# Decay recurrence of an attention + two MoE layers kernel: log cap by a ScalarE relu, ungated level scans, angles in radians, keys scaled on GpSimd

### Which function is being tuned?

```python
def _attn_ref(q, k, v, a_re, a_im):              # (4, 8, 768, 48) each
    mag = np.sqrt(a_re * a_re + a_im * a_im)
    scale = np.minimum(mag, 0.999) / (mag + 1e-06)
    a_re_n, a_im_n = (a_re * scale, a_im * scale)
    for t in range(S):
        ar, ai = (a_re_n[:, :, t, :, None], a_im_n[:, :, t, :, None])
        new_re = ar * S_re - ai * S_im
        new_im = ar * S_im + ai * S_re
        kv = np.einsum('bhd,bhe->bhde', k[:, :, t], v[:, :, t])
        S_re, S_im = (new_re + kv, new_im)
        y[:, :, t] = np.einsum('bhd,bhde->bhe', q[:, :, t], S_re)
...
def reference(**kwargs):
    attn_out = _attn_ref(**attn_kwargs)
    x = attn_out.transpose(0, 2, 1, 3).reshape(B * S, H * D)
    x = _moe_ref(x=x, **moe_kwargs)              # 8 experts, 384 -> 1024 -> 384, full ones closed
    return _moe2_ref(x=x, **moe2_kwargs)         # skip test, one expert a row
```

### Which lines change?

Three parts. (1) The capped half logarithm min(0.5 ln(mag^2), ln 0.999) becomes a relu of its shortfall below the cap, made by ScalarE right after the logarithm (`halves_` on VectorE goes); the correction term is added inside the level scan as its second operand, one scan of 128 per tile without a gate, twelve a chunk in place of two of 780 (`log_steps` on GpSimd goes). (2) The angles stay in radians: ScalarE's copy scaled by 1/2pi goes, and VectorE scales when it rounds (now to int32) and reduces. (3) GpSimd multiplies the keys by their decays, in its program before and between the sine packs; VectorE keeps the queries. The squares of the imaginary parts go to another buffer, and ScalarE's table sets are preloaded by name, with one for both logarithm and exponential.

```diff
...
         half_pi = sb("half_pi", [P, 1], F32)
+        cap_log = sb("cap_log", [P, 1], F32)
+        cap_inverse = sb("cap_inverse", [P, 1], F32)
         split_sb = sb("split_sb", [P, (H // 2) * XW], F32)
...
         gate = at(HALF // P * RUN, BF16)
+        turns = sn.bitcast(I32)
...
+        def im_squared(n):
+            return t1 if n == 0 else keys[1] if n == 1 else en
+
         def pair(b, i):
...
             link(pool.memset(by_run(gate)[:, :, 0:2], 0.0))
+            link(pool.memset(cap_log[:, :], LN_CAP))
+            link(pool.memset(cap_inverse[:, :], 1.0 / 0.999))
             pool.memset(half_pi[:, :], math.pi / 2).then_inc(ev("constants"), 1)
...
                 pool.wait_ge(ev("carried"), 2 * (n - 1) + g + 1)
-                pool.tensor_tensor(half(mg, g), half(mg, g), half(t1, g), ALU.add).then_inc(ev("mag2"), 1)
-
-            def log_steps(n, g):
-
-                pool.wait_ge(ev("tangent"), 2 * n + 2)
-                pool.wait_ge(ev("halved"), 2 * n + g + 1)
-                pool.wait_ge(ev("corrections"), 2 * n + g + 1)
-                pool.tensor_tensor(in_run(t2, g), in_run(t2, g), by_tile(t1, g), ALU.subtract).then_inc(ev("log_steps"), 1)
+                pool.tensor_tensor(half(mg, g), half(mg, g), half(im_squared(n), g), ALU.add).then_inc(ev("mag2"), 1)
...
+            def scaled_keys(n, g):
+
+                pool.wait_ge(ev(f"qk_in{g}"), 32 * (n + 1))
+                pool.wait_ge(ev("decayed"), 2 * (2 * n + g) + 2)
+                pool.tensor_tensor(half(kn, g), half(kn, g), half(en, g), ALU.mult).then_inc(ev("keys_scaled"), 1)
+
             for n in range(NC):
...
                         magnitude(n + 1, g)
-                for g in range(2):
-                    for a in (1, 3):
-                        pack_sines(n, g, a)
-                if n + 1 < NC:
-                    for g in range(2):
-                        log_steps(n + 1, g)
+                scaled_keys(n, 0)
+                pack_sines(n, 0, 1)
+                scaled_keys(n, 1)
+                pack_sines(n, 0, 3)
+                for a in (1, 3):
+                    pack_sines(n, 1, a)
...
                     act.wait_ge(ev(f"decays_in{g}"), 32 * (n + 1))
-                    act.wait_ge(ev("halved"), 2 * (n - 1) + g + 1)
-                    act.wait_ge(ev("log_steps"), 2 * (n - 1) + g + 1)
+                    if n >= 2:
+                        act.wait_ge(ev(f"packed{g}"), PACKS * (n - 1))
                     act.activation(half(mg, g), half(are, g), ACT.Square).then_inc(ev("squared"), 1)
-                    act.activation(half(t1, g), half(aim, g), ACT.Square).then_inc(ev("squared"), 1)
+                    act.activation(half(im_squared(n), g), half(aim, g), ACT.Square).then_inc(ev("squared"), 1)
                     yield
...
+                act.preload_act_table_set("natural_log")
                 for g in range(2):
...
                     act.activation(half(mg, g), half(mg, g), ACT.Ln).then_inc(ev("log_mag"), 1)
+                    act.wait_ge(ev("log_mag"), 2 * n + g + 1)
+                    if n == 0:
+                        act.wait_ge(ev("runs_cleared"), 2)
+                    act.activation(in_run(t2, g), by_tile(mg, g), ACT.Relu, scale=-0.5, bias=cap_log[:, 0:1])\
+                       .then_inc(ev("shortfall"), 1)
                     yield
...
+                act.preload_act_table_set("natural_log_exp_and_others")
                 for g in range(2):
...
                 for g in range(2):
+                    if n >= 1:
+                        act.wait_ge(ev("levels"), 2 * (n - 1) + g + 1)
                     act.wait_ge(ev("log_mag"), 2 * n + g + 1)
...
                     act.wait_ge(ev("inverted"), 2 * n + g + 1)
-                    act.activation(half(t1, g), half(t1, g), ACT.Ln, scale=1e-6, bias=1.0).then_inc(ev("corrections"), 1)
+                    act.activation(half(t1, g), half(t1, g), ACT.Ln, scale=1e-6 / 0.999, bias=cap_inverse[:, 0:1])\
+                       .then_inc(ev("corrections"), 1)
                     if g == 1:
...
                     act.activation(in_run(cs, g), in_run(cs, g), ACT.Arctan, scale=-1.0).then_inc(ev("angles"), 1)
-                    act.wait_ge(ev("angles"), 2 * n + g + 1)
-                    act.activation(in_run(cs, g), in_run(cs, g), ACT.Copy, scale=1.0 / TWO_PI).then_inc(ev("in_turns"), 1)
                     yield
...
+                act.preload_act_table_set("natural_log_exp_and_others")
                 for g in range(2):
...
                         act.wait_ge(ev(f"packed{g}"), PACKS * n)
-                    act.activation(by_tile(ep, g), in_run(t2, g), ACT.Exp).then_inc(ev("decayed"), 1)
-                    yield
-                    act.activation(by_tile(en, g), in_run(t2, g), ACT.Exp, scale=-1.0).then_inc(ev("decayed"), 1)
+                    act.activation(by_tile(ep, g), in_run(t2, g), ACT.Exp, scale=-1.0).then_inc(ev("decayed"), 1)
+                    yield
+                    if 1 <= n < NC - 1:
+                        act.wait_ge(ev("mag2"), 2 * (n + 1) + g + 1)
+                    act.activation(by_tile(en, g), in_run(t2, g), ACT.Exp).then_inc(ev("decayed"), 1)
                     yield
...
                     u = 2 * n + g
-                    dve.wait_ge(ev("in_turns"), u + 1)
+                    dve.wait_ge(ev("angles"), u + 1)
                     if n >= 1:
...
                     yield
-                    dve.tensor_scalar(by_tile(sn, g), in_run(t3, g), MAGIC, MAGIC, ALU.add, ALU.subtract).then_inc(ev("rounded"), 1)
+                    dve.tensor_scalar(by_tile(turns, g), in_run(t3, g), 1.0 / TWO_PI, None, ALU.mult).then_inc(ev("rounded"), 1)
                     dve.wait_ge(ev("rounded"), u + 1)
                     yield
-                    dve.tensor_tensor(in_run(t3, g), in_run(t3, g), by_tile(sn, g), ALU.subtract).then_inc(ev("reduced"), 1)
+                    dve.scalar_tensor_tensor(in_run(t3, g), in_run(t3, g), 1.0 / TWO_PI, by_tile(turns, g), ALU.mult, ALU.subtract)\
+                       .then_inc(ev("reduced"), 1)
                     dve.wait_ge(ev("reduced"), u + 1)
-                    dve.tensor_copy(by_run(cs, g)[:, :, 1], by_run(t3, g)[:, :, RUN - 1]).then_inc(ev("carried"), 1)
+                    dve.tensor_scalar(by_run(cs, g)[:, :, 1], by_run(t3, g)[:, :, RUN - 1], TWO_PI, None, ALU.mult).then_inc(ev("carried"), 1)
                     yield
...
                 for g in range(2):
-                    dve.wait_ge(ev("log_steps"), 2 * n + g + 1)
-                    dve.tensor_tensor_scan(all_runs(t2, g), gate, all_runs(t2, g), 0.0, ALU.mult, ALU.add).then_inc(ev("levels"), 1)
-                    yield
-
-            def halves_(n):
-
-                for g in range(2):
-                    dve.wait_ge(ev("log_mag"), 2 * n + g + 1)
-                    if n >= 1:
-                        dve.wait_ge(ev("decayed"), 2 * (2 * (n - 1) + g + 1))
-                    dve.tensor_scalar(in_run(t2, g), by_tile(mg, g), 0.5, LN_CAP, ALU.mult, ALU.min).then_inc(ev("halved"), 1)
+                    dve.wait_ge(ev("shortfall"), 2 * n + g + 1)
+                    dve.wait_ge(ev("corrections"), 2 * n + g + 1)
+                    for j in range(HALF // P):
+                        falls = in_run(t2, g)[:, j, :]
+                        level = dve.tensor_tensor_scan(falls, falls, by_tile(t1, g)[:, j, :], 0.0, ALU.add, ALU.add)
+                    level.then_inc(ev("levels"), 1)
                     yield
...
                     dve.wait_ge(ev("waves"), 3 * (u + 1))
+                    scaled(n, g)
                     for a, (dst, src, wave) in enumerate(((ep, qn, cs), (qn, qn, sn), (en, kn, cs), (kn, kn, sn))):
-                        if a % 2 == 0:
-                            scaled(n, g, a // 2)
-                        dve.wait_ge(ev("scaled"), 2 * u + a // 2 + 1)
+                        if a == 0:
+                            dve.wait_ge(ev("scaled"), u + 1)
+                        if a == 2:
+                            dve.wait_ge(ev("keys_scaled"), u + 1)
                         dve.tensor_tensor(by_tile(dst, g), by_tile(src, g), in_run(cs, g) if wave is cs else by_tile(sn, g), ALU.mult)\
...
                     dve.wait_ge(ev("squared"), 2 * (g + 1))
-                    dve.tensor_tensor(half(mg, g), half(mg, g), half(t1, g), ALU.add).then_inc(ev("mag2"), 1)
+                    dve.tensor_tensor(half(mg, g), half(mg, g), half(im_squared(1), g), ALU.add).then_inc(ev("mag2"), 1)
...
-            def first_log_steps():
-
-                for g in range(2):
-                    dve.wait_ge(ev("halved"), g + 1)
-                    dve.wait_ge(ev("corrections"), g + 1)
-                    dve.tensor_tensor(in_run(t2, g), in_run(t2, g), by_tile(t1, g), ALU.subtract).then_inc(ev("log_steps"), 1)
-
-            def scaled(n, g, a):
-
-                if a == 0:
-                    dve.wait_ge(ev(f"qk_in{g}"), 32 * (n + 1))
-                t, e = ((qn, ep), (kn, en))[a]
```

(20 more changed lines are left out.)

### What does the profiler show before the change?

The page is one execution under the profiler, slowest core; times in us unless marked ns, Lnnn a source line. Parts: engine busy times, 40 slices in busy tenths (PEclk is TensorE's granted clock), DMA queues, the critical chain, the costliest instruction groups (busy, mean ns, idle before and its releaser), DMA issues.

```text
span 877.7 us, 15041 instructions
## 1 busy us (share of the span) xinstructions
PE 744.6 (85%) x5483; PEld 554.5 (63%) x5483; DVE 466.8 (53%) x1248; ACT 320.2 (36%) x589; POOL 216.0 (25%) x280
## 2 busy tenths in 40 slices
PE   0086988899984279999999999999869999999997
PEld 0075978888883245555565655566536788877885
DVE  6979999999945746555464646463303500000000
ACT  7889898987611011111112121112111222222221
POOL 0345564745251010201111111112612210000000
PEclk9999899888986569997999999999969999999999
DMA  8294966868451313222140505063332899988991
GB/s 284 61 275 99 274 154 219 189 214 215 118 138 28 116 57 111 89 75 97 33 166 28 171 28 171 28 243 127 124 104 80 307 362 372 322 310 301 326 325 59
DMA packets 93100, 149.24 MB, mean 170 GB/s; under 512 B 21781, under 2 KB 70577, under 8 KB 92272
## 3 DMA queue, kind: packets, MB, share of 16 engines
q1 hardware_dynamic: 65584, 116.12, 39.8%
q0 software_dynamic: 11328, 23.80, 9.4%
q10 hardware_dynamic: 16128, 8.52, 3.5%
HBM read 112.58 MB, written 19.93 MB: 151 GB/s over the span
## 4 chain that ended last, share of the span: by engine, by line
PE 64%; DVE 12%; issue 6%; DMA 5%; SPq 5%; ACT 5%; another core or an unknown queue 1%; POOL 1%; ACTq 0%; DVEq 0%; POOLq 0%
PE bank L975 15%; PE bank L988 14%; PE bank L1093 9%; PE bank L1102 9%; PE bank L927 6%; SPq L282 5%; DMA arena<-in_a_im 3%; PE bank L860 2%; PE bank L1012 2%; DMA arena<-sorted 2%; PE bank L964 1%; DVE arena L1178 1%; DMA arena<-arena 1%; PE bank L1001 1%; DVE arena L1193 1%
## 5 line engine op out<-in xcount | busy, mean ns | idle before, releaser
L975 PE MATMUL bank<-arena 128*128 128x384 f32 x384 | 145.7, 514 | 0.0
L988 PE MATMUL bank<-arena 128*128 128x384 f32 x384 | 142.1, 505 | 0.0
L860 PE MATMUL bank<-arena 96*128 96x224 f32 (+1 forms) x384 | 89.5, 397 | 16.6 <-ACT arena L611 9.6
L1093 PEld LDWEIGHTS bank<-arena 128*128 128x128 f32 x816 | 94.1, 192 | 5.4 <-ACT arena L767 0.9
L1093 PE MATMUL bank<-arena 128*128 128x128 f32 x816 | 94.7, 275 | 0.7 <-ACT arena L767 0.7
L1102 PE MATMUL bank<-arena 128*128 128x384 f32 x272 | 93.4, 486 | 0.0
L860 PEld LDWEIGHTS bank<-arena 96*128 96x128 f32 x384 | 79.9, 228 | 21.0 <-issue 14.7
L409 POOL DMA_DIRECT2D arena<-arena x129 | 72.0, 569 | 81.9 <-DVE arena L1218 76.5
L988 PEld LDWEIGHTS bank<-arena 128*128 128x128 f32 x384 | 69.1, 193 | 34.7
L975 PEld LDWEIGHTS bank<-arena 128*128 128x128 f32 x384 | 68.6, 194 | 35.1 <-issue 3.0
L1671 DVE SCALAR_TENSOR_TENSOR arena<-bank,arena 128x384 f32<-128x384 f32 x17 | 10.5, 616 | 148.9 <-PE bank L1102 148.9
(11 more groups left out here) (266 smaller groups left out, 1160.9 us busy)
## 6 DMA issues: line engine op xcount, KB each, us to landing
arena<-in_moe_w SPq DMA_DIRECT2D x50, 1536.0 KB, 7.7
arena<-arena POOLq DMA_DIRECT2D x47, 144.0 KB, 3.6
arena<-arena SPq DMA_DIRECT2D x46, 144.0 KB, 3.7
arena<-in_v SPq DMA_DIRECT2D x6, 1024.0 KB, 10.0
arena<-in_a_re SPq DMA_DIRECT2D x12, 384.0 KB, 4.3
arena<-in_a_im SPq DMA_DIRECT2D x12, 384.0 KB, 4.9
arena<-in_q SPq DMA_DIRECT2D x12, 384.0 KB, 6.6
arena<-in_k SPq DMA_DIRECT2D x12, 384.0 KB, 7.4
```

Of the source, the lines that this page charges most:

```text
L860: mm = pe.matmul(bank[i][:, to:to + width], keys[p][0:SD, j * KW + e * P:j * KW + (e + 1) * P], queries[p][0:SD, from_:from_ + width], sta ...
L975: mm = pe.matmul(pP[f % 2][:, 0:CAP], w1_sb[p][:, kt * FF + f * P:kt * FF + (f + 1) * P], xeT[p][:, kt * CAP:(kt + 1) * CAP], start=(kt == ...
L988: mm = pe.matmul((pY, pKV)[m % 2][:, 0:DM], hT[p][:, f * CAP + t * P:f * CAP + (t + 1) * P], w2_sb[p][:, f * DM:(f + 1) * DM], start=(f == ...
L1093: mm = pe.matmul(slot_hidden[f % 4][:, 0:P], w1_sb[p][:, kt * FF + f * P:kt * FF + (f + 1) * P], xeT[p][:, kt * P:(kt + 1) * P], start=(kt ...
```

### What were the times without the change?

| | us |
|---|---|
| median of 3 runs | 859.75 (855.81 to 861.17) |
| the profiled execution: span | 877.7 |
| PE / DVE / ACT / POOL busy in it | 744.6 / 466.8 / 320.2 / 216.0 |

### Did it help?

Run time went up by 0.7%.

The changed kernel took 863.76 us (median of 11 runs, 858.94 to 868.65), the kernel before in the same comparisons 858.19 us (854.35 to 861.17). The ratio is 1.007, 95% interval 1.0042 to 1.0097: about 6 us slower. The forecast was 857.5 us, a little faster.

A forecast was written before the change was run, and what follows sets the result against it. The prediction took nearly full VectorE to bound the attention, TensorE close behind. VectorE's -4 us over five chunks was to come through as -3.5, the start to add 1.5: about -2 us, 857.5 us, range 849 to 866.

The forecast's parts named there:

- VectorE is the limit in the attention: In the attention, VectorE was called nearly full, 37.6 of 40 us in a chunk's period, with TensorE close behind at 36.
- VectorE's work falls by 0.8 us a chunk, 4 in all: VectorE in the attention: -3.1 + 0.6 + 0.4 + 1.9 - 0.6, about -0.8 us a chunk, -4 over five chunks.
- The capped halves: VectorE in each chunk: the two capped halves go, saving 2 x 0.60 us.
- GpSimd's operation shuts VectorE out of operations on two SBUF operands: In the attention: GpSimd's tensor operation, 1.7 us alone, excludes VectorE's operations on two SBUF operands, such as the products.
- The key scaling costs VectorE 1.7 us in the first half of a chunk and 0.2 us in the second, under the masks that read PSUM, and saves 1.9: Each chunk: VectorE stands 1.7 us in the first half, some 0.2 in the second; two removed scalings save 2 x 0.95.
- Twelve short scans cost 0.6 us a chunk: VectorE's level scans: twelve of 128 replace two of 780, some 0.06 us of start each, 0.6 us more a chunk.
- ScalarE's swap of a copy for a relu is mostly off the path: ScalarE in the attention: a copy becomes a relu and one table load is saved, mostly off the path; no separate size.
- At the start the removed work saves 1 to 2 us, GpSimd's packs end 2 to 4 us later, net 1.5 us late: Kernel start: removed angle copy, halves and subtractions save 1 to 2 us; GpSimd's issues end 2 to 4 later; net +1.5.
- Removing the GpSimd subtractions relieves the state updates: VectorE in the attention: the removed GpSimd subtractions give back about 0.6 us a chunk on average.
- Rounding to int32: VectorE's rounding may lose the fast form of the scalar operation: 0 to 0.8 us a chunk, counted as 0.4.

### Why was the prediction wrong?

The forecast was 2 us faster; the kernel became 6 us slower, inside the stated range but on the other side. The main cause is the key scaling on GpSimd. Moved alone into the old kernel it cost 5.7 us (863.0 us, ratio 1.0067), and in the best arrangement of the rest it cost 7.3 us by the ratios (1.0026 with it, 0.9941 without). Two placements cost as well: ScalarE's new relus stand too early, and GpSimd's magnitude sum gets in between the short scans. Averaged over the eight combinations of the three, the key scaling costs 4.3 us, the relus 3.7 and the magnitude sum 2.7, each with some 1.8 to either side, so this average alone doesn't rank them. With all three undone the kernel took 852.05 us, 0.9941 of the old one: the rest of the change is worth 5 us, and the three ate it. With the keys alone back on VectorE the ratio was still 1.0046.

- **VectorE is the limit in the attention.** Right in the main. It had 39 us of work in a period of 40 to 42. But it isn't the only limit: with the key scaling left out altogether it had 16.5 us less to do than in the changed kernel, and the kernel took 2.5 us less.
- **VectorE's work falls by 0.8 us a chunk, 4 in all.** It rose by 3.7 us up to the attention's end (235.8 after 232.1). The capped halves (6.7 us) went as forecast. Two terms of the sum were too low by about 3.8 us each over six chunks: scalings and products, forecast to stay even, grew by 3.8, and the level scans, forecast to grow by 3.6, grew by 7.4.
- **GpSimd's operation shuts VectorE out of operations on two SBUF operands.** Right in kind. The query scaling took 1.74 us on average instead of 0.95.
- **The key scaling costs VectorE 1.7 us in the first half of a chunk and 0.2 us in the second, under the masks that read PSUM, and saves 1.9.** This is the step that failed most. The second key scaling stands in GpSimd's program behind its first packs and comes when VectorE is at the second half's query scaling, not at the masks. With the key scaling moved alone into the old kernel, it cost in one chunk 1.5 us in the first half (two products took 3.32 us instead of 1.83) and 1.6 in the second (the query scaling took 2.55 instead of 0.96): 3.1 us instead of 1.9. Over six chunks scalings and products took 72.7 us instead of 66.7, 1 us more a chunk instead of none.
- **Twelve short scans cost 0.6 us a chunk.** The cost by themselves was about right: 3.88 us for twelve against 3.44 for two, 0.44 more. What was missed is GpSimd's magnitude sum. Beside the two long scans it had waited until both were over (5.33 us for a sum of 1.8); between the short ones it gets in, and the scans of a chunk take 5.46 us. With the sum held back until they had ended, all scans took 23.3 us instead of 29.6, and the kernel took 2.7 us less on average.
- **ScalarE's swap of a copy for a relu is mostly off the path.** Wrong at the start, where ScalarE is on it. The relus stand ahead of the first exponentials that VectorE's tangents need, and again ahead of ScalarE's packs of the first keys, 1.7 us each time. With the keys on VectorE and the relus behind the arctangents, the first matmuls began at 46.0 us instead of 50.5 and the ratio was 0.9976 instead of 1.0046. In later chunks ScalarE waits for the load of the decays ahead of the squares (up to 3.8 us at a time in the changed kernel), so relus moved to that place fall into a wait. Whether they cost anything in their old place in those chunks wasn't measured apart.
- **At the start the removed work saves 1 to 2 us, GpSimd's packs end 2 to 4 us later, net 1.5 us late.** About right, with the relus as a further loss. The packs of the first half ended at 45.4 instead of 42.1 us, 3.3 later, but their transfers landed sooner, and the first matmuls began only 0.8 us later. With all three undone they began 2.2 us earlier than in the old kernel, which is what the removed work saves. The key scaling moved alone into the old kernel made them 1.8 us later.
- **Removing the GpSimd subtractions relieves the state updates.** Right: 11.8 to 8.8 us, 0.6 us a chunk over five. Rounding to int32 took the same 0.56 us as before, so nothing was lost by the type, but the magnitude sum held it to 1.99 and 2.00 us in two chunks: 2.9 us in all where 2.4 were counted for the type. That the sums nearly agree is luck.

### What carries over to other kernels?

Work moved from VectorE to GpSimd was no burden here where it ran beside VectorE operations that read PSUM; beside operations on two SBUF operands (and beside the one-operand rounding) VectorE stands for the GpSimd operation, which at this size is twice as long as its own (1.8 us after 0.95). So before such a move, look in the timeline for what VectorE will be doing when GpSimd gets to the work. When a long scan is cut into short ones, look which GpSimd operation had been waiting behind it: here it got in between the short ones, and holding it back until they had ended helped. Before an operation is added to an engine that is idle on average, look at the start, where the same engine may be the chain, and put it where that engine waits for a load.

### What did the runs show of the hardware?

How long a GpSimd sum waited differed between two cases. A GpSimd sum on SBUF that asked at 144.58 us ran into a state update of VectorE and then had to wait until two scans of 1.7 us, back to back, were both over (5.33 us); in the changed kernel one asking at 189.13 us was done in 2.29 us, in the midst of twelve scans of 0.32 us. A VectorE scalar operation with a single SBUF operand, which takes 0.56 us where one on two operands takes 0.95, was also held, to 2.00 us. Operations with one operand in PSUM weren't: two masks took 1.27 us and the 96x384 sum 0.54 us with or without a GpSimd sum beside them.

The Trainium skill, page "SBUF — State Buffer", section "Who interferes with whom", states that a VectorE instruction with two SBUF inputs contends with a GpSimd instruction that reads SBUF, that the fast two-port forms do too, and that the second to issue fully blocks. The traces agree on both kinds (0.95 to 2.53 us for the scaling that began at 204.75 beside a GpSimd product on record from 204.63 to 206.45, 0.56 to 2.00 us for the rounding). By that section the lock is held for the whole instruction; that the wait could last over two instructions is this trace's.

One VectorE product was held for longer than a GpSimd operation takes. All 48 products of the changed kernel (min/median/max in ns, first and last start):

```profile
L1234 DVE TENSOR_TENSOR arena<-arena x48: 941/951/3768, 35.7 to 247.9; 128x768 f32<-128x768 f32 x48
```

The longest began at 40.34 us, 1.1 us before the key scaling on GpSimd (41.42 to 43.27), and ended at 44.1. By the order of these recorded starts the product came first and had had time to end, so the section doesn't explain this one.

Not shown is why this happens, nor why GpSimd gets in between short scans and not between two long ones. The two kinds of scan differ in more than length: the long ones read a bf16 gate, the short ones f32 alone.
